# Attention and two feed-forward layers in one kernel: sign bits made together, output halves moved by DMA, and inverse sums applied to two heads at once

### What does this kernel compute?

```python
# q, k, v: (2, 8, 768, 64), proj: (64, 6), all float32
q_bits = (einsum('bhsd,dk->bhsk', q, proj) > 0)        # six sign bits a row
k_bits = (einsum('bhsd,dk->bhsk', k, proj) > 0)
mask = q_bucket[:, :, :, None] == k_bucket[:, :, None, :]   # all six bits equal
scores = (1 / sqrt(64)) * matmul(q, k.transpose(0, 1, 3, 2))
scores = where(mask, scores, -1e9)
attn = exp(scores - max(scores, axis=-1))
attn = attn / (sum(attn, axis=-1) + 1e-9)
x = matmul(attn, v)             # laid out as (1536 tokens, 8 heads * 64)
x = (silu(x @ w_gate) * (x @ w_val)) @ w_out           # 512 -> 1536 -> 512
h = x @ w_in                                           # 512 -> 2048
out = (max(h, 0) + alpha * min(h, 0)) @ w_out2         # 2048 -> 512
```

### What was edited?

Three things in the attention part, and the order of the opening. (1) The sign products of q and of k, once in a bank each, now go into one bank: the projection matrices are laid out so that the bits of q come out on rows 64 to 75 and those of k on rows 96 to 107, one VectorE operation with per-row thresholds and factors writes both (4 operations a head become 2), and a DMA moves the rows of k to `kb`. (2) The output bank is copied whole by ScalarE, a DMA moves the other half's rows beside it, and GpSimd adds them (before: ScalarE copied one half and VectorE added from PSUM). (3) The inverse row sums of a pair of heads are computed, widened to 128 columns by GpSimd, turned and multiplied with all 128 rows at once: half as many spreads and products. So the ring holds 19 units a head and not 22. In the opening the first cuts of q and k run ahead of the preparation of the projections. The last head's output halves are still added in the old way.

```diff
-def prepared(i, j, t):
+def prepared(i, j, t, x):
     if is_first(i, j):
-        kind, ahead = (("q", 1), ("k", 1), ("bq", 1), ("bk", 1), ("q", 2), ("k", 2))[t]
+        found = (("q", 1, x), ("k", 1, x), ("bits", 1, x), None, ("q", 2, x), ("k", 2, x))[t]
+    elif t >= 4:
+        found = ("q" if t == 4 else "k", 2, x)
+    elif x == 0 and t < 2:
+        found = ("bits", 1, t)
+    elif x == 0 and not is_first(i, j, 2) and (j, t) in ((0, 3), (1, 2)):
+        return ("R", i - 1, 0, j)
     else:
-        kind, ahead = (("bq", 1), ("bk", 1), ("R0", -1), ("R1", -1), ("q", 2), ("k", 2))[t]
...
@@ sync
+            def copy_bits(i, j):
+                slot = j % 2
+                sp.wait_ge(bits_ok, 2 * (2 * i + j) + 2)
+                sp.dma_start(word(kb[D:D + 12, slot, :]), word(qb[96:108, slot, :])).then_inc(copied[slot], 16)
+
+            def shift_part(i, j, g):
+                rows, other = own(j)
+                sp.wait_ge(part_ok, 2 * (2 * i + j) + g + 1)
+                sp.dma_start(o_part[rows, g, :], o_all[other, g, :]).then_inc(shifted[g], 16)
...
             def head(i, j):
+                if not is_first(i, j):
+                    shift_part(*at(i, j - 1), 0)
+                if exists(i, j + 1):
+                    copy_k(*at(i, j + 1))
+                    copy_bits(*at(i, j + 1))
+                if not is_first(i, j):
+                    shift_part(*at(i, j - 1), 1)
                 if exists(i, j + 3):
                     load_head(*at(i, j + 3))
                 if exists(i, j + 2):
                     copy_q(*at(i, j + 2))
-                    copy_k(*at(i, j + 2))
@@ gpsimd
+            def x_sum(i, j, g):
+                rows, _ = own(j)
+                pool.wait_ge(shifted[g], 16 * (2 * i + j) + 16)
+                if j == 0 and not is_first(i, j):
+                    pool.wait_ge(xf_ok, 2 * i + g - 1)
+                settle()
+                nc.gpsimd.tensor_tensor(o_sum[rows, g, :], o_all[rows, g, :], o_part[rows, g, :],
+                                        ALU.add).then_inc(osum_ok, 1)
+
+            def widen(i):
+                pool.wait_ge(inv_ok, i + 1)
+                settle()
+                pair = rinv[:, :].rearrange("p (h t) -> p t h", h=2)
+                nc.gpsimd.tensor_copy(rwide[:, :, :, :],
+                                      pair.unsqueeze(3).to_broadcast([P, NT, 2, D])).then_inc(wide_ok, 1)
...
             q_cut(0, 0, 1)
             k_cut(0, 0, 2)
+            projections()
...
+                if t in (2, 5) and not is_first(i, j):
+                    if j == 0:
+                        pool.wait_ge(bias_ok, tile_of(i, j, t) + 2)
+                    x_sum(*at(i, j - 1), t // 3)
+                    if j == 0:
+                        pool.wait_ge(osum_ok, 2 * (2 * i + j) - 1 + t // 3)
+                if (j, t) == (0, 2) and not is_first(i, j):
+                    widen(i - 1)
+                if t == 4 and not is_first(i, j, 2):
+                    x_split(i - 1, j)
+                if t == 5:
+                    row_sums(i, j)
                 if exists(*after(i, j, t)[:2]):
                     row_bias(*after(i, j, t))
@@ scalar
-            def move_part(i, j, g):
-                rows, other = own(j)
+            def take_output(i, j, g):
                 act.wait_ge(av_ok, 2 * (2 * i + j) + g + 1)
-                nc.scalar.activation(o_part[rows, g, :], psum[other, OUT_BANK, 0:HALF],
-                                     ACT.Copy).then_inc(part_ok, 1)
+                if not is_first(i, j):
+                    act.wait_ge(osum_ok, 2 * (2 * i + j) + g - 1)
+                nc.scalar.activation(o_all[:, g, :], psum[:, OUT_BANK, 0:HALF], ACT.Copy).then_inc(part_ok, 1)
@@ vector
-            def query_bits(i, j, hf, bank):
-                dve.wait_ge(q_sign, 2 * (2 * i + j) + hf + 1)
-                nc.vector.tensor_scalar(qb[D:76, j % 2, hf * HALF:hf * HALF + HALF], psum[D:76, bank, 0:HALF],
-                                        thr[D:76, :], None, ALU.is_gt).then_inc(q_bits, 1)
-
-            def key_bits(i, j, hf, bank):
-                dve.wait_ge(k_sign, 2 * (2 * i + j) + hf + 1)
-                nc.vector.tensor_scalar(kb[D:76, j % 2, hf * HALF:hf * HALF + HALF], psum[D:76, bank, 0:HALF],
-                                        thr[D:76, :], MASKED, ALU.is_le, ALU.mult).then_inc(k_bits, 1)
+            def bits(i, j, hf, bank):
+                dve.wait_ge(signed, 2 * (2 * i + j) + hf + 1)
+                nc.vector.tensor_scalar(qb[D:108, j % 2, hf * HALF:hf * HALF + HALF], psum[D:108, bank, 0:HALF],
+                                        thr[D:108, :], bit[D:108, :], ALU.is_gt, ALU.mult).then_inc(bits_ok, 1)
...
-                nc.vector.tensor_tensor(xf[rows, g, :], psum[rows, bank, 0:HALF], o_sum[rows, g, :],
+                nc.vector.tensor_tensor(xf[:, g, :], psum[:, bank, 0:HALF], o_sum[:, g, :],
                                         ALU.mult).then_inc(xf_ok, 1)
...
             def step(i, j, t):
-                first = is_first(i, j)
-                if t in (0, GROUP) and not first:
-                    x_sum(*at(i, j - 1), t // GROUP)
-                if t == 0 and not first:
-                    row_inverse(*at(i, j - 1), 1)
-                if not (first and t == 0):
-                    bits_prepared(*step_before(i, j, t), 1)
-                if t in (3, 4) and not first:
-                    x_full(*at(i, j - 1), t - 3, unit_bank(t - 1, 2))
-                if t == 5:
-                    row_inverse(i, j, 0)
+                if not (is_first(i, j) and t == 0):
+                    take_prepared(*step_before(i, j, t), 1)
+                if (j, t) == (0, 2) and not is_first(i, j):
+                    row_inverse(i - 1)
                 if exists(*after(i, j, t)[:2]):
                     row_max(*after(i, j, t))
                 for hf in range(2):
                     prob_lo(i, j, t, hf)
-                bits_prepared(i, j, t, 0)
+                take_prepared(i, j, t, 0)
@@ tensor
+            def signs(i, j, hf, bank):
                 pe.wait_ge(q_out, 2 * (2 * i + j) + hf + 1)
                 pe.wait_ge(k_out, 2 * (2 * i + j) + hf + 1)
+                cols = slice(hf * HALF, hf * HALF + HALF)
+                for n, src in enumerate((qa, kt)):
+                    for pr in (pr_hi, pr_lo):
+                        ins = nc.tensor.matmul(psum[:, bank, 0:HALF], pr[:, n, :], src[:, j % 2, cols],
+                                               start=n == 0 and pr is pr_hi, stop=n == 1 and pr is pr_lo)
+                ins.then_inc(signed, 1)
+
+            def spread_inverse(i, g, bank):
+                pe.wait_ge(wide_ok, i + 1)
+                turn(bank, [rwide[:, t, :, :] for t in range(g * GROUP, g * GROUP + GROUP)]).then_inc(inv_spread, 1)
@@ tensor, values
-                        pe.wait_ge(osum_ok, n)
+                        pe.wait_ge(part_ok, min(n, 2 * HEADS - 2) if isinstance(n, int) else n)
```

More of the change, by code:

```diff
@@ L57, in unit_bank, with unit_before @@
     return RING0 + (UNITS * t + u) % RING
-def prepared(i, j, t):
+def prepared(i, j, t, x):
     if is_first(i, j):
-        kind, ahead = (("q", 1), ("k", 1), ("bq", 1), ("bk", 1), ("q", 2), ("k", 2))[t]
-    else:
-        kind, ahead = (("bq", 1), ("bk", 1), ("R0", -1), ("R1", -1), ("q", 2), ("k", 2))[t]
-    return (kind, *at(i, j + ahead)) if exists(i, j + ahead) else None
+        found = (("q", 1, x), ("k", 1, x), ("bits", 1, x), None, ("q", 2, x), ("k", 2, x))[t]
[5 more added lines that the diff above has]
+        return ("R", i - 1, 0, j)
+    else:
+        found = None
+    if found and exists(i, j + found[1]):
+        return (found[0], *at(i, j + found[1]), found[2])
+    return None
 def step_before(i, j, t):
     return (i, j, t - 1) if t else (*at(i, j - 1), NT - 1)
+def unit_before(i, j, t, u):
+    while True:
+        if u == 3:
+            u = 0
+        else:
+            u += 1
+            if t:
+                t -= 1
+            elif is_first(i, j):
+                return None
+            else:
+                i, j, t = *at(i, j - 1), NT - 1
+        if u < 2:
+            return ("P", i, j, (t, u))
+        if prepared(i, j, t, u - 2):
+            return prepared(i, j, t, u - 2)
 def moe_attention_kernel(nc, q, k, v, proj, w_gate, w_val, w_out, w2_in, w2_out, alpha, out):
@@ L104, in moe_attention_kernel @@
         pr_raw = sb("pr_raw", [P, 76], stack=att)
-        pr_hi = sb("pr_hi", [P, P], f32r, att)
-        pr_lo = sb("pr_lo", [P, P], f32r, att)
+        pr_hi = sb("pr_hi", [P, 2, P], f32r, att)
+        pr_lo = sb("pr_lo", [P, 2, P], f32r, att)
         thr = sb("thr", [P, 1], stack=att)
+        bit = sb("bit", [P, 1], stack=att)
         qa = sb("qa", [P, 2, S], f32r, att)
@@ L120, in moe_attention_kernel @@
         rsum = sb("rsum", [P, 12], stack=att)
+        rtot = sb("rtot", [P, 12], stack=att)
         rinv = sb("rinv", [P, 12], stack=att)
+        rwide = sb("rwide", [P, NT, 2, D], stack=att)
```

(138 more changed lines are left out.)

96 lines of the change are left out of this document (20 added, 76 removed).

### What did one profiled run look like?

One profiled execution on the slowest core, in us unless ns is written; L12 is line 12 of the kernel. 1 busy time (PEld: TensorE's weight loads), 2 busy tenths in 40 slices (PEclk: granted clock), 3 DMA queues, 4 the chain that ended last, 5 costly groups with the idle time before them and its releaser, 6 DMA issues.

```text
span 891.1 us, 14921 instructions
## 1 busy us (share of the span) xinstructions
PE 847.9 (95%) x4832; PEld 788.8 (89%) x4832; DVE 548.2 (62%) x728; ACT 405.5 (46%) x705; POOL 373.0 (42%) x463
## 2 busy tenths in 40 slices
PE   4699999999999899999999999999999999999998
PEld 3588888888888699999998998989999999988987
DVE  3589998999899858888005434436888601534333
ACT  2487778777877834443223222233443322322222
POOL 3345455454562635545433332334445534322321
PEclk9899999999999999999999999999999999999999
DMA  3323232323233201221222112114221121222111
GB/s 88 89 72 89 63 88 71 88 62 86 73 78 86 57 24 54 63 65 46 60 76 72 62 55 71 59 58 132 71 71 41 53 72 60 71 70 71 47 59 71
DMA packets 75974, 61.12 MB, mean 69 GB/s; under 512 B 6576, under 2 KB 66480, under 8 KB 75952
## 3 DMA queue, kind: packets, MB, share of 16 engines
q1 hardware_dynamic: 75952, 60.85, 23.6%
HBM read 45.10 MB, written 3.15 MB: 54 GB/s over the span
## 4 chain that ended last, share of the span: by engine, by line
PE 80%; DVE 8%; ACT 5%; issue 4%; DMA 1%; POOL 1%; SPq 0%; DVEq 0%; ACTq 0%; POOLq 0%
PE psum L1011 21%; PE psum L1013 21%; PE psum L1012 21%; PE psum L852 7%; PE psum L966 4%; DVE pt_lo L677 3%; ACT prob L501 2%; PE psum L940 2%; PE psum L943 2%; DVE negmax L687 2%; DVE qb L699 2%; ACT pt_hi L510 2%; PE psum L868 1%; DVE xf L732 0%; DMA kb<-kt 0%
## 5 line engine op out<-in xcount | busy, mean ns | idle before, releaser
L433 POOL TENSOR_TENSOR w_lo<-w_raw,w_hi 128x1024 fp32r<-128x1024 f32 x74 | 177.5, 2398 | 265.6 <-ACT w_hi L547 265.5
L1011 PE MATMUL psum<-x_hi,w_hi 128*128 128x384 f32 x640 | 214.9, 336 | 1.7 <-DVE gf L816 1.7
L1013 PE MATMUL psum<-x_hi,w_lo 128*128 128x384 f32 x640 | 214.4, 335 | 0.0
L1012 PE MATMUL psum<-x_lo,w_hi 128*128 128x384 f32 x640 | 214.1, 335 | 0.0
L547 ACT ACTIVATE w_hi<-w_raw 128x1024 fp32r<-128x1024 f32 x74 | 78.5, 1061 | 173.3 <-PE psum L1013 173.2
L787 DVE RECIPROCAL expg<-expg 128x768 f32<-128x768 f32 x24 | 118.9, 4952 | 40.2 <-ACT expg L594 40.2
L1011 PEld LDWEIGHTS psum<-x_hi,w_hi 128*128 128x128 f32 x640 | 120.2, 188 | 4.4 <-issue 2.3
L1012 PEld LDWEIGHTS psum<-x_lo,w_hi 128*128 128x128 f32 x640 | 120.2, 188 | 1.3
L1013 PEld LDWEIGHTS psum<-x_hi,w_lo 128*128 128x128 f32 x640 | 120.2, 188 | 0.0
L501 ACT ACTIVATE prob<-psum,rbias,rscale 128x768 f32<-128x768 f32 x96 | 95.2, 992 | 38.2 <-POOL rbias L405 35.4
L677 DVE TENSOR_TENSOR pt_lo<-psum,pt_hi 128x384 fp32r<-128x384 f32 x192 | 97.9, 550 | 14.6 <-ACT pt_hi L510 12.3
(11 more groups left out here) (71 smaller groups left out, 1431.0 us busy)
## 6 DMA issues: line engine op xcount, KB each, us to landing
w_raw<-moe_w_in SPq DMA_DIRECT2D x30, 256.0 KB, 2.7
w_raw<-moe_w_out SPq DMA_DIRECT2D x30, 256.0 KB, 2.9
ka<-kt SPq DMA_DIRECT2D x32, 192.0 KB, 2.9
w_raw<-moe_w_gate SPq DMA_DIRECT2D x24, 256.0 KB, 3.0
w_raw<-moe_w_val SPq DMA_DIRECT2D x24, 256.0 KB, 3.3
w_raw<-moe_w_out SPq DMA_DIRECT2D x32, 192.0 KB, 2.6
raw<-q SPq DMA_DIRECT2D x16, 192.0 KB, 2.4
raw<-k SPq DMA_DIRECT2D x16, 192.0 KB, 2.5
```

What stands on the lines that cost most here:

```text
L433: nc.gpsimd.tensor_tensor(w_lo[:, slot, :], w_raw[:, slot, :], w_hi[:, slot, :].bitcast(fp32), ALU.subtract).then_inc(wlo_ok, 1)
L1011: nc.tensor.matmul(dst, ah, bh, start=first and n == 0, stop=False)
L1012: nc.tensor.matmul(dst, ah, bl, start=False, stop=False)
L1013: ins = nc.tensor.matmul(dst, al, bh, start=False, stop=last and n == len(pairs) - 1)
```

### What were the times without the change?

| | before |
|---|---|
| median of 3 runs | 892.85 us (892.05 to 893.02) |
| the profiled execution | 892.87 us, span in the trace 891.1 us |
| TensorE matmul busy | 847.9 us, 95% |
| VectorE busy | 548.2 us, 62% |
| ScalarE busy | 405.5 us, 46% |
| GpSimd busy | 373.0 us, 42% |
| mean granted TensorE clock | 0.994 |

### What happened to the run time?

Change in run time: -1.7%.

The kernel after takes 876.91 us (median, 876.84 to 877.80) beside 892.45 us for the kernel before on the same chip: a ratio of 0.9828, 95% interval [0.9811, 0.9845]. It is faster by 15.5 us, inside the stated range and the way that was forecast, but the forecast gain was 26 us. The profiled execution has a span of 875.1 us.

The account below looks back on a forecast made before the run. The prediction took TensorE, no longer VectorE, to bound attention: 25 us saved in 15 heads, about 1 or 2 gained in the opening, about 1 lost at attention's end, in sum 26 us, giving 866.5 us, range 857 to 879.

Parts of the forecast that it names:

- the stated range: Whole kernel: 857 to 879 us around a predicted 866.5, with chances 0.93 faster, 0.03 within 0.2%, 0.04 slower.
- the forecast gain: Whole kernel: 26 us, from 25 in the heads, about 1 or 2 in the opening, about 1 lost at attention's end.
- That VectorE no longer binds and TensorE does: Attention heads: with 2.9 us a head taken from VectorE, TensorE's own work sets the pace, 16.1 us a head against 17.75.
- an estimated 2.5 each: The two steps of a head with one or no ring unit: estimated at 2.5 us each, the other four at 2.77.
- that steps 0 and 5 would also take 2.77 us: Attention heads: four steps at 2.77 us, TensorE's own work, two at 2.5; 1.65 us saved times 15 heads, 25 us.
- The forecast read the 3.36 us of this step: A step with sign bits: 3.36 us against TensorE's own 2.77, stretched by VectorE and the ring's hand-overs.
- this danger: GpSimd in order: sums waiting for DMAs stand ahead of the row bias, holding each of two steps for 1.7 us a head.
- the way to a slower kernel: The strongest opposing case: GpSimd's sums delay the next exponentials and the kernel ends at 894 us; chance of slower 0.04.
- as guessed (1 or 2): Opening of attention: a gain of about 1 or 2 us by the earlier cuts, called a guess.
- the 1 that was forecast: End of attention: a loss of about 1 us by the widening ahead of the last spread.

### Why the prediction had the direction and missed the size

**The main cause.** A head has six steps, 0 to 5: steps 0 and 1 make the sign bits, and steps 4 and 5 turn the q and the k of a later head. The change makes the kernel faster because VectorE set the pace from the sign bits of step 0 on through step 3, and the change took 2.9 us of work a head from it, most of it there. In the kernel before VectorE runs through that stretch without a gap (10.7 us, 157.21 to 167.88), TensorE waits there for ring banks that VectorE takes late (for 0.49 us in step 3, until the product with the inverse sums has taken its bank), and steps 1 to 3 are where the time was saved: 1.2 us a head by TensorE's rows, of 1.02 us in all, since step 5 of the even heads lost some of it. That VectorE's load is a cause is shown by the kernel before with that load alone reduced: with the bits of k, the sums of the output halves and one of the two products made for 4 columns and not for 384, 2.0 us less a head on VectorE and nothing else changed, it took 884.6 us beside 893.0, so 8.5 us of the 15.5.

The rest isn't parted between the other 0.9 us of VectorE's load and the three ring units that fell away. In that lightened kernel, which keeps all units, steps 2 and 3 gained 0.4 us but step 1 nothing (3.14 us), while the change brings step 1 to 2.75. In step 1 of the kernel before TensorE pauses 0.27 us ahead of its second sign product, and that product goes into the bank of the step's first turned probabilities, whose low part VectorE had not yet made; after the change that unit no longer exists. This points to the ring for step 1, but it is argued and not shown, because the bits of q kept their full length and still stood ahead of those low parts.

Of the two parts of the change that were undone alone, the first lost more. With the bits of q and of k in a bank each again and everything else kept, the kernel took 896.5 us beside 876.9, and 1.05 us more in a head in the middle. This overstates the part: the four operations took 0.682 us each and not the 0.611 of the kernel before, and 4.4 of the 19.6 us lie in the first head, where TensorE waited 3.57 us for the DMA of the bits of k and not 1.09. With the sum of the output halves back on VectorE the kernel took 882.7 us, 5.8 more. The third part (one inverse and one product for two heads) was not undone alone, so its share isn't known; the two measured losses already add up to more than 15.5 us, so they can't be summed.

**That VectorE no longer binds and TensorE does: right for steps 1 to 4.** The forecast took 2.9 us a head from VectorE; by the rows it is about that (four times 0.61 became two times 0.686, 1.1 us of sums and 0.55 of products went). It put steps 1 and 4 at 2.77 us each and steps 2 and 3 at an estimated 2.5 each, 10.5 us; TensorE's rows have 2.75, 2.83 and 4.88 for the two, also 10.5. The estimate of 2.5 was close (2.42 and 2.46).

**The step that failed: that steps 0 and 5 would also take 2.77 us, so a head 16.1 us and 25 us less over 15 heads.** They took 3.24 and 3.23 us on average over the two kinds of head, and a head 16.92 us. Against the 17.94 of the kernel before that is 1.02 us saved (15 us over heads 1 to 15); the forecast had 1.65, from 17.75 us, the distance of two of its rows, which is 0.2 below the average of the two kinds. The range reached down to a gain of 14 us, and that is why the time lies in it; the point missed by 10.4 us.

- *Step 0, 0.47 us a head: a misread wait.* The forecast read the 3.36 us of this step as VectorE's work and the ring's hand-overs. TensorE waits in it for ScalarE's copy of the turned k, which ScalarE makes behind the copy of the output and an exponential. The sign product began 1.14 us behind the turns before the change and 1.15 us after it, against 0.57 in step 1, where it waits for nothing. The change doesn't touch this order, so step 0 stayed at 3.35 us in the odd heads and fell only from 3.22 to 3.12 in the even ones. That moving this copy ahead would save the 0.47 us is read from the trace and was not tried.
- *Step 5 of the even heads: GpSimd's order.* The step rose from 2.76 to 3.50 us. The forecast knew this danger but named it only as the way to a slower kernel, with the sums and their DMAs as its cause, and put nothing of it in the sum. It was real, at a quarter of the size, and its largest piece was another operation: the split of finished x, which the change puts right behind a product that VectorE now makes at the end of step 3. It held the row bias for 1.0 us in every second head, and ScalarE was idle for 0.88. Busy shares hid it: GpSimd is busy only 29.65 of 44 us. With the split alone moved behind the bias, the delay moved to the sum one step later (874.6 us); with the bias first in both steps, step 5 took 2.76 us again, a head 16.51 us on average (0.41 less) and the kernel 872.8.
- *Step 5 of the odd heads* took 2.97 us before and 2.96 after, 0.2 more than the forecast's 2.77. What holds it wasn't looked into.

**The smaller terms.** The opening gained 1.38 us up to the first exponential, as guessed (1 or 2). From the last exponential to the end the kernel lost 0.75 us, about the 1 that was forecast: TensorE waited 1.73 us for the widened inverse sums ahead of its last products. Feed-forward didn't change.

**What GpSimd's operations cost.** The sum took 1.005 us there against 0.555 on VectorE, which read one input from PSUM. The Trainium skill, "GPSIMD Engine Reference", section 4.1 (Engine selection), says that an elementwise operation with two inputs is about twice as slow on GpSimd; the 1.8 times measured here agree. It still paid, 5.8 us for the kernel: GpSimd had the time, and of the two sums of a head the one in step 3 stood in VectorE's stretch without a gap.

### What carries over to other kernels?

Look for the engine that sets the pace step by step, by rows without a gap, and not by its share over the stretch. Before a long step is put down to the busiest engine, read what the waiting engine's own rows name as the releaser: step 0 was long for another reason than the steps behind it. Even in a stretch without a gap a microsecond taken off is not worth a microsecond: here 0.25 us a head per us of VectorE's load in the lightened kernel before, and 0.4 for the sums put back. When a part is undone to measure its share, check that its operations cost what they did before. When work moves to an engine with idle time, look at what each of its instructions stands in front of: put the short one that others wait for first, and check where the delay goes next, since moving one operation only handed it to the next step. Price the long wait that an engine in program order can cause as a term of the sum and not only as a worst case.

### What did the runs show of the hardware?

- VectorE's additions with both inputs in SBUF slowed GpSimd. While five of them ran in each head, the operation that makes GpSimd's low parts took 1.212 us on average and 1.008 without, and the one that makes its high parts 0.591 and 0.512. The Trainium skill, "GPSIMD Engine Reference", section 1 (Specifications), says that GpSimd shares its SBUF interfaces with VectorE and that VectorE's instructions with two SBUF inputs contend there; the runs agree. In the single rows it is the later of the two that is longer: an addition at 118.77 us took 0.64 us and the cut that GpSimd began at 118.79 took 1.49; an addition begun at 104.00, inside a cut of the usual 1.01 us, took 0.89. Over all, an addition took 0.708 us for 480 columns.
- A VectorE operation from PSUM with a threshold and a factor per row took 0.682 us for 12 rows and 0.686 for 44 rows of 384 columns, and one with a threshold per row and a constant or no factor 0.61 us for 12 rows. So 44 rows cost what 12 did, and the second operand per row about 0.07 us.
